# Attention: own scores copied over the other triangle in PSUM, with twelve transposes a pair and the sums taken with the step of the values

### What does this kernel compute?

```python
batch, n_heads, seq, head_dim = (2, 8, 768, 64)
n_sink, window = (4, 128)
scores = scale * np.matmul(q, k.transpose(0, 1, 3, 2))
is_sink = pos[None, :] < int(n_sink)
rel = pos[:, None] - pos[None, :]
in_window = (rel >= 0) & (rel < int(window))
scores = np.where(is_sink | in_window, scores, -1000000000.0)
scores = scores - np.max(scores, axis=-1, keepdims=True)
a = np.exp(scores)
a = a / (np.sum(a, axis=-1, keepdims=True) + 1e-09)
x = np.matmul(a, v)          # then experts(x), then the gated layer
```

### What was edited?

The scores of the key tile before stay in columns 0 to 127, the sinks in 128 to 131, and the own scores in 132 to 259. A query sees its own keys up to itself and the keys before from behind itself on, two complementary triangles. So one predicated copy on VectorE writes the own scores over the lower triangle of the block before, in PSUM; mask, minimum and exponential then work on 132 columns, and one block a tile and head is transposed. The two parts are told apart again in the sums: with W the mixed weights and L the lower triangle, the sum is (own values - values before) times (W where L) plus (values before) times W, arranged in the code by `PTa` (all of W, copied by ScalarE for both heads), `PTm` (W times a triangle, by VectorE, after ScalarE's copy) and `dva` (values before minus own, by GpSimd). Masks and exponentials run two steps ahead and transposes alternate between two banks. The copy of the sums moves to ScalarE, and the strips of the expert weights are loaded and split on another schedule.

```diff
+STRIPS_OF = ((0, 1), (2,), (3,), (), (), (4,), (5, 6), (7,))
...
+            def step_values(p):
+
+                s = p % 2
+                pool.wait_ge(v_in[s], 32 * (p // 2 + 1))
+                if p >= 2:
+                    pool.wait_ge(s_["weighed"], GROUPS * (p - 1))
+                nc.gpsimd.tensor_tensor(dva[s][:, :, :, :], va[s][:, :, 0:STRICT, :], va[s][:, :, 1:T, :], ALU.subtract)\
+                    .then_inc(s_["values_stepped"], 1)
...
             for p in range(PAIRS):
-                if p >= 2:
-                    gather_sinks(p)
+                if p + 1 < PAIRS:
+                    step_values(p + 1)
                 if 1 <= p <= KT:
                     split_x(p - 1)
-                split_strip(p)
-                if p == 0:
-                    gather_sinks(1)
+                for i in STRIPS_OF[p]:
+                    split_strip(i)
+                if p + 1 < PAIRS:
+                    gather_sinks(p + 1)
                 scale_x(p)
...
-                    nc.scalar.activation(Pa[s][:, h, t, a:WIN], Pa[s][:, h, t, a:WIN], ACT.Exp, bias=NMa[:, s, h, t:t + 1], scale=-1.0,
+                    nc.scalar.activation(Pa[s][:, h, t, 0:BLK], Pa[s][:, h, t, 0:BLK], ACT.Exp, bias=NMa[:, s, h, t:t + 1], scale=-1.0,
...
-                nc.scalar.activation(PTa[:, 0, blk * P:(4 * g + 3) * P], banks[:, A_TURN, a:], ACT.Copy).then_inc(s_["turned_in_act"], 1)
+                nc.scalar.activation(PTa[:, 2 * g:2 * g + 2, :, :].rearrange("p t h q -> p (t h q)"), banks[:, A_TURN + i % 2, :], ACT.Copy)\
+                    .then_inc(s_["turned_in_act"], 1)
...
             for i in range(FIRST_STEADY, STEPS):
-                if i + 1 < STEPS:
-                    exp_tile(i + 1, 0)
                 copy_group(i)
-                if i + 1 < STEPS:
-                    exp_tile(i + 1, 1)
+                if i + 2 < STEPS:
+                    exp_tile(i + 2, 0)
+                if i % GROUPS == 0:
+                    take_x(i // GROUPS - 1)
+                if i + 2 < STEPS:
+                    exp_tile(i + 2, 1)
...
+            def select_tile(i, u):
+
+                p, g = divmod(i, GROUPS)
+                t = 2 * g + u
+                if t:
+                    dve.wait_ge(s_["scored"], T * p + t + 1)
+                    nc.vector.copy_predicated(banks[:, 2 * u:2 * u + 2, 0:P], own[:, :].bitcast(I32).unsqueeze(1).broadcast_to((P, 2, P)),
+                                              banks[:, 2 * u:2 * u + 2, BLK:WIN]).then_inc(s_["selected"], 1)
...
-                nc.vector.tensor_copy(PTa[:, 1, blk * P:(4 * g + 3) * P], banks[:, A_TURN + 1, a:]).then_inc(s_["turned_in_dve"], 1)
+                t = 2 * g - 1 + u
+                nc.vector.tensor_tensor(PTm[:, t:2 * g + 1, :, :].rearrange("p t h q -> p (t h) q"),
+                                        banks[:, A_TURN + i % 2, 2 * u * P:].rearrange("p (k q) -> p k q", q=P),
+                                        before[:, :].unsqueeze(1).broadcast_to((P, 4 - 2 * u, P)), ALU.mult).then_inc(s_["turned_in_dve"], 1)
...
-                if i + 1 < STEPS:
-                    mask_tile(i + 1, 0)
                 if last:
                     add_eps(p)
-                if i + 1 < STEPS:
-                    mask_tile(i + 1, 1)
+                if i + 2 < STEPS:
+                    select_tile(i + 2, 0)
                 if last:
                     invert_sums(p)
+                if i + 2 < STEPS:
+                    mask_tile(i + 2, 0)
                 copy_group(i)
+                if i + 2 < STEPS:
+                    select_tile(i + 2, 1)
+                    mask_tile(i + 2, 1)
                 if last:
                     copy_sinks(p)
-                if g == 0:
-                    take_x(p - 1)
...
-                for key, t, n in KEYS_OF[g]:
-                    for h in range(2):
-                        at, blk = t % G3 * P, t + key
-                        last = nc.tensor.matmul(banks[h * D:(h + 1) * D, A_SUM + t // G3, at:at + n * P], va[s][:, h, key, :],
-                                                PTa[:, h, blk * P:(blk + n) * P],
-                                                start=(key == max(t - 1, 0) and t % G3 == 0), stop=False, skip_group_check=True)
+                for t in SUMMED_TILES[g]:
+                    at = slice(t % G3 * P, (t % G3 + 1) * P)
+                    for step in (False, True) if t else (False,):
+                        for h in range(2):
+                            last = nc.tensor.matmul(banks[h * D:(h + 1) * D, A_SUM + t // G3, at],
+                                                    dva[s][:, h, t - 1, :] if step else va[s][:, h, t, :],
+                                                    PTm[:, t - 1, h, :] if step else PTa[:, t, h, :],
+                                                    start=(not step and t % G3 == 0), stop=False, skip_group_check=True)
...
-                if i > FIRST_STEADY and i + 1 < STEPS:
-                    score_group(i + 1)
+                if i + 2 < STEPS:
+                    score_tile(i + 2, 0)
                 if i == STEPS - 1:
                     project("k", 0, 0, "masked", 2 * T * PAIRS)
                 turn_group(i)
+                if i + 2 < STEPS:
+                    score_tile(i + 2, 1)
                 weigh_keys(i - 1)
```

More of the change, by code:

```diff
@@ L18 @@
 F32R = mybir.dt.float32r
+I32 = mybir.dt.int32
 ALU = mybir.AluOpType
@@ L99 @@
 FIRST_STEADY = 2 * GROUPS - 1
-KEYS_OF = (((0, 0, 2),), ((1, 1, 2), (2, 2, 1)), ((2, 3, 1), (3, 3, 2), (4, 4, 2), (5, 5, 1)))
 A_TURN, A_SUM = 4, 6
 A_BLOCKS = 2 * T - 1
+STRICT = T - 1
+SUMMED_TILES = ((0, 1), (2,), (3, 4, 5))
+STRIPS_OF = ((0, 1), (2,), (3,), (), (), (4,), (5, 6), (7,))
 BLOCK_OF = [(t, j) for t in range(T) for j in range(t + 1)]
@@ L147, in fused_attention_experts_gated @@
         with ExitStack() as st:
-            PTa = sb("PTa", [P, 2, A_BLOCKS * P], F32, st)
+            PTa, PTm = sb("PTa", [P, T, 2, P], F32, st), sb("PTm", [P, STRICT, 2, P], F32, st)
             woT = sb("w_oT_raw", [P, KT, EK * P], F32, st)
@@ L185, in fused_attention_experts_gated @@
             kd = [sb(f"kd{s}", [P, KEXT], F32, st) for s in range(2)]
-            win0, win1, win = sb("win0", [P, BLK], F32, st), sb("win1", [P, WIN], F32, st), sb("win", [P, WIN], F32, st)
+            win0, win1, win = [sb(n, [P, BLK], F32, st) for n in ("win0", "win1", "win")]
+            own, before = sb("own", [P, P], F32, st), sb("before", [P, P], F32, st)
             pair_buffers(1)
@@ L190, in fused_attention_experts_gated @@
             RIa = sb("RIa", [P, 2, T], F32, st)
-            sb("spare", [P, 1444], F32, st)
+            dva = [sb(f"dva{s}", [P, 2, STRICT, D], F32, st) for s in range(2)]
+            sb("spare", [P, 1444 - 4 * STRICT * D], F32, st)
             qd = [sb(f"qd{s}", [P, S], F32, st) for s in range(2)]
@@ L207, in fused_attention_experts_gated @@
             vg = [sb(f"vg{b}", [P, T, VG], F32, st) for b in range(B)]
+            sb("spare_experts", [P, 340], F32, st)
             eKL0, eQL0 = sb("eKL0", [P, S], F32R, st), sb("eQL0", [P, S], F32R, st)
-            sb("spare_experts", [P, 400], F32, st)
+            sb("spare_end", [P, 60], F32, st)
             sb("keep_xH", [P, KT * S], F32R, st)
@@ L241, in fused_attention_experts_gated @@
             "consts", "pool_step",
-            "scored", "masked", "expd", "sums_inverted", "turned", "turned_in_act", "turned_in_dve", "sinks_zeroed",
+            "scored", "selected", "masked", "expd", "before_ready", "values_stepped", "sums_inverted", "turned", "turned_in_act", "turned_in_dve", "sinks_zeroed",
             "sinks_gathered", "sinks_turned", "sinks_in", "weighed", "x_taken", "x_scaled", "x_high", "x_low", "x_copied", "x1_high",
@@ L312, in load_strip @@
             def load_strip(i):
-                if i:
-                    sp.wait_ge(s_["wb_split"], 2 * i)
-                sp.dma_start(raw[0][:, 0:WB_STEP], w_b[:, i * WB_STEP:(i + 1) * WB_STEP]).then_inc(raw_in[0], 16)
+                if i >= 2:
+                    sp.wait_ge(s_["wb_split"], 2 * (i - 1))
+                if i == 1:
+                    sp.wait_ge(s_["turned"], 1)
+                sp.dma_start(raw[i % 2][:, 0:WB_STEP], w_b[:, i * WB_STEP:(i + 1) * WB_STEP]).then_inc(raw_in[i % 2], 16)
             def load_w_in(s):
@@ L330, in _ @@
             load_values(0)
+            load_strip(1)
             def spread_inverses(p):
@@ L349, in _ @@
                 if p + 1 < PAIRS:
-                    load_strip(p + 1)
+                    for i in STRIPS_OF[p + 1]:
+                        load_strip(i)
             sp.dma_start(g_col[:, :], g_ln).then_inc(small_in, 16)
@@ L388, in _ @@
             nc.gpsimd.memset(win[:, :], 0.0)
+            nc.gpsimd.memset(own[:, :], 1.0)
+            nc.gpsimd.memset(before[:, :], 1.0)
             nc.gpsimd.memset(sinks[:, :], 0.0).then_inc(s_["sinks_zeroed"], 1)
@@ L392, in _ @@
```

(125 more changed lines are left out.)

1 line of the change is left out of this document (removed).

### What does the profiler show before the change?

How to read it: one execution, slowest core, us unless ns; L and a number is a source line. 1 busy time by engine, 2 the same in 40 slices (tenths; PEclk the granted TensorE clock), 3 DMA queues, 4 the chain that set the end, 5 groups by cost and what they waited for, 6 DMA issues and landing times.

```text
span 352.9 us, 6978 instructions
## 1 busy us (share of the span) xinstructions
PE 344.9 (98%) x2592; PEld 290.2 (82%) x2592; DVE 191.6 (54%) x562; ACT 164.7 (47%) x457; POOL 108.6 (31%) x126
## 2 busy tenths in 40 slices
PE   7999988999999999999999999999999999999997
PEld 3677665666798898798989878999988889999886
DVE  3974779777633385755456675994479000354100
ACT  3881676777723565555445566641145114111111
POOL 5540675663323216510001288682013000000000
PEclk9999999999999999999999999999999999999999
DMA  7741646764221200000000043420000210000021
GB/s 275 263 168 51 224 158 215 216 212 129 70 72 38 60 2 2 1 2 3 0 2 2 0 113 98 106 61 0 0 2 0 89 61 30 0 2 0 35 85 61
DMA packets 13808, 25.63 MB, mean 73 GB/s; under 512 B 1648, under 2 KB 6096, under 8 KB 13776
## 3 DMA queue, kind: packets, MB, share of 16 engines
q1 hardware_dynamic: 13776, 25.20, 22.2%
HBM read 22.00 MB, written 3.19 MB: 71 GB/s over the span
## 4 chain that ended last, share of the span: by engine, by line
PE 90%; ACT 3%; DVE 3%; issue 1%; DMA 1%; SPq 0%; DVEq 0%
PE banks L1454 14%; PE banks L1229 13%; PE banks L1230 13%; PE banks L1231 13%; PE banks L1380 6%; PE banks L1352 6%; PE banks L1293 6%; PE banks L1335 6%; PE banks L1265 5%; PE banks L1251 4%; ACT Pa L543 3%; PE banks L1405 2%; PE banks L1301 2%; DMA qd<-in_qT 1%; PE banks L1361 1%
## 5 line engine op out<-in xcount | busy, mean ns | idle before, releaser
L543 ACT ACTIVATE Pa<-Pa,NMa 128x260 f32<-128x260 f32 (+1 forms) x96 | 46.2, 484 | 24.6 <-DVE NMa L830 24.6
L618 ACT ACTIVATE Pb<-Pb,NM 128x128 f32<-128x128 f32 (+5 forms) x48 | 31.7, 661 | 19.0 <-DVE NM L975 19.0
L830 DVE CUSTOM_DVE_ANT_0 Pa<-banks,win 128x260 f32<-128x260 f32 (+1 forms) x96 | 33.7, 401 | 8.8 <-PE banks L1251 8.4
L1086 DVE SCALAR_TENSOR_TENSOR G<-banks,g_col,b_row 128x384 f32<-128x384 f32 x16 | 9.9, 618 | 51.2 <-PE banks L1454 50.5
L975 DVE CUSTOM_DVE_ANT_0 Pb<-banks,causal 128x128 f32<-128x128 f32 (+5 forms) x48 | 27.7, 621 | 14.9 <-PE banks L1335 14.8
L1454 PE MATMUL banks<-w_sgL,vnH 128*128 128x384 f32 x96 | 32.4, 338 | 0.0
L667 ACT ACTIVATE gH<-G 128x384 fp32r<-128x384 f32 x16 | 8.4, 526 | 43.0 <-DVE G L1089 43.0
L1251 PE MATMUL banks<-kd,qd 64*128 64x260 f32 (+1 forms) x192 | 26.4, 392 | 0.5 <-DVE NMa L830 0.3
L1265 PEld LDWEIGHTS banks<-ident,Pa 128*128 128x128 f32 x176 | 18.9, 141 | 8.7 <-issue 4.6
L1265 PE MATMUL banks<-ident,Pa 128*128 128x128 f32 x176 | 24.5, 280 | 0.7 <-ACT PTa L553 0.7
L1293 PE MATMUL banks<-PTa,va 128*64 128x256 f32 (+1 forms) x224 | 23.9, 343 | 0.2
(11 more groups left out here) (169 smaller groups left out, 894.4 us busy)
## 6 DMA issues: line engine op xcount, KB each, us to landing
kd<-in_kT SPq DMA_DIRECT2D x8, 396.0 KB, 4.5
qd<-in_qT SPq DMA_DIRECT2D x8, 384.0 KB, 5.9
va<-in_v SPq DMA_DIRECT2D x8, 384.0 KB, 3.5
R<-inverses SPq DMA_DIRECT2D x16, 192.0 KB, 3.4
out<-O SPq DMA_DIRECT2D x11, 256.0 KB, 2.0
raw<-in_w_sgT SPq DMA_DIRECT2D x9, 256.0 KB, 2.7
w_in_raw<-in_w_in SPq DMA_DIRECT2D x2, 1024.0 KB, 9.3
raw<-in_w_b SPq DMA_DIRECT2D x8, 193.0 KB, 3.3
```

The lines of the kernel that those rows point to most:

```text
L543: nc.scalar.activation(Pa[s][:, h, t, a:WIN], Pa[s][:, h, t, a:WIN], ACT.Exp, bias=NMa[:, s, h, t:t + 1], scale=-1.0, accum_out=RSa[:, s, ...
L618: nc.scalar.activation(Pb[e][t][:, :], Pb[e][t][:, :], ACT.Exp, bias=NM[:, e, t:t + 1], scale=-1.0, accum_out=RS[:, 2 * duo + e, t:t + 1]) ...
L830: nc.vector.tensor_tensor_reduce(out=Pa[s][:, h, t, a:WIN], in0=banks[:, 2 * u + h, 0:WIN - a], in1=m[:, :], scale=-SCALE, scalar=3.0e38, ...
```

### How long did it take before?

| what | value |
|---|---|
| median of 3 runs | 353.72 us (352.93 to 354.73) |
| profiled execution: its time; its span | 354.88 us; 352.9 us |
| busy, share of span | PE 344.9 us (98%), DVE 191.6 (54%), ACT 164.7 (47%), POOL 108.6 (31%) |
| TensorE clock | full speed in all 40 slices |
| transposes of the attention, L1265 | 24.5 us, x176 |
| values times weights, L1293 | 23.9 us, x224 |
| exponentials of the attention, L543 | 46.2 us, x96 |
| copy of the sums, DVE L872, 128x768, 63.7 to 93.5 us | x3, mean 958 ns |
| exponentials 128x260 and 128x132, ACT, 63.7 to 93.5 us | mean 503 and 394 ns |

### What happened to the run time?

The kernel now needs 2.0% more time.

The changed kernel took 362.06 us (median of 4 runs, 359.28 to 383.63) against 354.23 us before: ratio 1.0201, 95% interval 1.0165 to 1.0238. Run again beside the experiments it took 359.89 us against 354.13 us: 1.0136 (1.0087 to 1.0186). The prediction was 346.2 us with a range up to 351.0 us, so it missed, and on the other side.

What follows compares the result with a forecast made beforehand. TensorE was taken to bound the attention, 9.90 of 9.90 us busy in later pairs. The terms, 9.6 us over 8 pairs plus 2 us of early waits minus 4 us, gave 7.6 us less: 346.2 us, range 342.0 to 351.0 us.

Steps and rivals of the forecast that it cites:

- Twelve transposes instead of 22 save 1.4 us a pair: On TensorE: 10 of 22 transposes a pair go, 0.14 us each, so 1.4 us a pair less.
- 44 short products cost 0.2 us more than 28: On TensorE: products with the values become 44 short instructions, 2.6 to 3.3 us against 2.8; counted 0.2 us more.
- The rest of TensorE's work, which the sum leaves as it is: On TensorE: only transposes and products with the values were counted as changing, giving a period of about 8.7 us.
- VectorE stays near 7.3 us, the select costs 0.35 to 0.45 us: On VectorE: masks 1.0 us and sums' copy 0.96 us less a pair, five predicated copies about 2.0 us more.
- Two steps of lead take 2 us of early waits away: In the early pairs: running two steps ahead removes about 2 us of TensorE's waits on VectorE.
- The failed step: 4 us given back for new waits in the tighter rhythm and at both ends of the attention.
- ScalarE gains and loses about 1 us: On ScalarE: work added and work removed, about 1 us each.
- The way to the other side: Predicated copy twice as long, TensorE waiting 0.5 us in each of 24 steps: about 356 us; slower by over 0.5%: 0.05.
- 1.2 us a pair: On TensorE: net saving from fewer transposes and shorter products, 9.6 us over 8 pairs.

### Why was the prediction wrong?

It forecast 346.2 us, 7.5 us less; the kernel took 359.9 to 362.1 us, 5.8 to 7.8 us more than before.

**The main cause: new waits in VectorE's queue, most of all at the start.** With VectorE's copy of group 2 and the sums' first addition put behind the low parts of w_in at the start (rounding remainders of a weight matrix, which TensorE's fused products with w_o need), the changed kernel fell from 359.89 to 355.47 us. With the addition of 1e-9 to the row sums left out alone it took 356.04 us, and with both edits 352.68 us, against 354.13 us before. So these two things together account for 7.2 us and turn the sign. Single, they are worth 4.4 and 3.8 us, which overlap: in the traces each of them alone brought the first pair forward by the same 3.9 us.

- *At the start.* VectorE works in order, and three new delays stood in its queue ahead of what TensorE needed. Its masked copy of group 2 waited 1.56 us for ScalarE's copy of the same blocks. The addition behind it took 0.90 us, not 0.16, and ended with a subtraction of values on GpSimd that the change had added. The low parts of w_in then began 3.0 us later (22.38 us, before 19.40) and took 2.98 us beside GpSimd's next subtraction; with the addition left out they fell between the two subtractions and took 1.21 us. So TensorE stood still 2.95 us, and its granted clock was then 0.50 from 26 to 29 us. The 24 fused products took 7.20 us in the chain, not 5.74. By the start of its transpose of sinks and inverse sums, pair 0 was 5.0 us late: 0.8 us of that was there ahead of the gap, 2.7 us is the longer gap, and 1.5 us the products at the lower clock. Another 2.3 us went up to pair 1. Of these, 1.3 us is scores done earlier than before; against that stand new waits, 1.36 us of the last products of pair 0 for VectorE's copy of the sinks, again behind a masked copy, and 0.55 us of the next sums for their bank.
- *In the pairs.* The addition on 12 columns takes 0.17 us alone and up to 1.75 us when GpSimd is scaling 768 columns (1.82 us). The kernel before had two such holds, 1.60 us at 45.59 us and 1.75 us at 56.62 us, and TensorE waited 1.10 and 1.25 us behind them. The change moved where the additions and GpSimd's scaling fall against each other, and put select and masks for two steps ahead behind them. A pair with such a hold lasted 10.2 to 10.7 us, the others between pair 1 and pair 6 9.5 to 9.8 us. How many pairs are hit differed between traces: one after pair 1 in the changed kernel's, where it cost 0.6 us, four with the start mended, where they cost 4 us against the kernel with both edits. The Trainium skill's page "SBUF — State Buffer" (Who interferes with whom) says that a VectorE operation of the kind of this addition can run in a two-port mode, and that it and a GpSimd operation then exclude each other for a whole instruction. The trace agrees: each held addition ended with GpSimd's instruction. The reciprocal took 0.22 us whether GpSimd was scaling or not.

**The prediction, step by step.**

- *Twelve transposes instead of 22 save 1.4 us a pair.* Four take 0.59 us in the chain, twelve about 1.8 us against 2.97: 1.2 us. Nearly right.
- *44 short products cost 0.2 us more than 28.* 24 took 1.46, 12 took 0.81 and 8 took 0.59 us: 2.86 against 2.83 us. Right, and a little better.
- *The rest of TensorE's work, which the sum leaves as it is.* Missed: a term put at nothing. The diff cuts the scores from three blocks of eight matmuls into six of four, and they took 3.62 us a pair instead of 3.02. TensorE's own pair is then 9.3 us, which the kernel reached when nothing else held it (9.31 us), and not 8.7.
- *VectorE stays near 7.3 us, the select costs 0.35 to 0.45 us.* The select took 0.42 us, and VectorE was busy 6.5 to 6.9 us in pairs without a hold. Right for the select, somewhat high for the load. But a queue's load says nothing of its order, and the order was the trouble.
- *Two steps of lead take 2 us of early waits away.* Pairs 1 and 2 fell from 11.06 and 11.18 to 9.50 and 9.58 us, and the waits of 1.10 and 1.25 us were gone. But that was mostly luck and not the lead. In the kernel before, those waits followed the two held additions. In the changed kernel's trace the additions of these pairs fell ahead of GpSimd's scaling and took 0.17 us each. With the start mended and the same lead they took 1.63 and 1.67 us again, TensorE waited 0.80 and 0.84 us, and the pairs lasted 10.36 and 10.74 us. No run changed the lead alone.
- *The failed step: 4 us given back for new waits in the tighter rhythm and at both ends of the attention.* This was one number without a row behind it. The start alone cost 7.3 us up to pair 1, 6.0 us without the scores that had only moved, and each held addition 0.6 to 1.2 us. The start could have been read off the diff and the chain before: VectorE's w_in piece at 19.40 us stood on that chain, and the diff put a wait for ScalarE ahead of it.
- *ScalarE gains and loses about 1 us.* Right as a sum, wrong as a place. The copy of the sums went ahead of exponentials that the next scores depend on, and set the pair at 9.58 us. With that copy behind them, on top of both edits, the pair took 9.31 us and the kernel 351.01 us; with the two score tiles also together behind the transposes it took 349.75 us, against 354.80 us for the kernel before beside them.
- *The way to the other side* named a select of twice the cost with waits in every step. The select had its cost, and the time came by waits at a few places instead.

The five pairs from 1 to 6 show the sizes. By the forecast of 1.2 us a pair and 2 us of early waits they would have won 8.0 us; they won 3.5 us. Of the 4.5 us missing, roughly, the cut of the scores is 3.0 us (0.6 us each), ScalarE's order 1.4 us (9.58 instead of 9.31 us each) and the one held addition 0.6 us; the early waits gave 0.4 us more than forecast.

The idea of the change was sound as far as the runs go: 10 transposes a pair less were worth time once VectorE's and ScalarE's queues were put in order. How much is not shown. The kernels that came out ahead all leave out the addition of 1e-9, and the kernel before was not run without it; its two holds had cost TensorE 1.10 and 1.25 us, so up to about 2.4 us of the lead could have been had there too, by this estimate. Left open as well: the 2.3 us between pair 0 and pair 1, which were read from the trace and not tried, and how the start divides between the wait for ScalarE and the work slowed beside GpSimd.

### What carries over to other kernels?

When a change makes one engine's copy wait for another's, walk through the in-order queues at the irregular places, the start above all: whatever stands behind the new wait inherits it. Add up busy time to see what a pair could take, and then follow one loop of dependencies through all engines to see what it will take. A tiny SBUF-to-SBUF operation in VectorE's queue is not cheap while GpSimd works: look at its longest duration, not at its median.

### What did the runs show of the hardware that was not expected?

- An addition of 12 columns on VectorE took 0.16 to 1.75 us, by whether a GpSimd instruction on SBUF (a multiplication of 1.82 us, a subtraction of 1.56 us) was under way; the reciprocal of the same 12 columns took 0.21 to 0.23 us.
- Two VectorE subtractions of 128x512 took 1.21 us in all with GpSimd idle, and 2.98 us beside GpSimd's subtraction of 128x640 and its splitting of a strip.
- One gap of 2.95 us brought TensorE's granted clock to 0.50 for about 3 us, 1.5 us of extra time on 24 products. In the kernel before, gaps of up to 1.25 us left it at 1.00.
- Eight score matmuls of 260 columns took 1.08 us in one block and 1.28 us in two blocks of four with other work between, 0.2 us for the one cut.
- A predicated copy of 128x256 within PSUM took 0.42 us, 0.35 us from start to start in a row of instructions.
